# Chunk 14 back to summed products, tile 0's sums split, the fourth inverse run in chunk 11

**Profiler page.** How to read it: one execution, slowest core, us unless ns; L and a number is a source line. 1 busy time by engine, 2 the same in 40 slices (tenths; PEclk the granted TensorE clock), 3 DMA queues, 4 the chain that set the end, 5 groups by cost and what they waited for, 6 DMA issues and landing times.

```text
span 1207.5 us, 22116 instructions
## 1 busy us (share of the span) xinstructions
PE 1177.0 (97%) x7802; PEld 1060.3 (88%) x7802; DVE 925.7 (77%) x1341; ACT 813.9 (67%) x1330; POOL 272.8 (23%) x283
## 2 busy tenths in 40 slices
PE   8998999999999999999999999999999999999997
PEld 5666899999999999999989889999999999999997
DVE  4777877878778787787886567787777878777776
ACT  2466666665666656666565477887788778778876
POOL 6675544334443344431200000000000000000000
PEclk9999999999999999999999999999999999999999
DMA  9882011202112122020001730101001000001100
GB/s 284 275 221 83 23 44 53 97 36 75 44 53 96 44 66 82 15 88 18 1 19 35 290 128 1 36 35 35 1 34 34 18 16 34 34 0 34 36 18 18
DMA packets 37908, 77.12 MB, mean 64 GB/s; under 512 B 3392, under 2 KB 24640, under 8 KB 37184
## 3 DMA queue, kind: packets, MB, share of 16 engines
q1 hardware_dynamic: 37824, 76.02, 19.1%
HBM read 45.86 MB, written 30.15 MB: 63 GB/s over the span
## 4 chain that ended last, share of the span: by engine, by line
PE 91%; DVE 4%; issue 2%; ACT 1%; DMA 1%; POOL 0%; SPq 0%; DVEq 0%; ACTq 0%
PE bank L553 21%; PE bank L555 21%; PE bank L554 21%; PE bank L750 6%; PE bank L749 6%; PE bank L748 6%; PE bank L486 2%; PE bank L527 2%; PE bank L515 2%; PE bank L497 2%; DVE h L1203 1%; DVE h_lo L1208 1%; DMA f<-filt 1%; PE bank L746 1%; DVE h L1189 1%
## 5 line engine op out<-in xcount | busy, mean ns | idle before, releaser
L553 PE MATMUL bank<-xn_hi,gv_hi 128*128 128x250 f32 (+1 forms) x1008 | 284.4, 282 | 3.0 <-ACT h L844 1.6
L554 PE MATMUL bank<-xn_lo,gv_hi 128*128 128x250 f32 (+1 forms) x1008 | 281.7, 279 | 0.0
L555 PE MATMUL bank<-xn_hi,gv_lo 128*128 128x250 f32 (+1 forms) x1008 | 280.8, 279 | 0.0
L989 ACT CAST rt_hi<-right 128x750 fp32r<-128x750 f32 (+1 forms) x192 | 177.5, 930 | 81.5 <-DVE right L1267 51.3
L1275 DVE TENSOR_TENSOR rt_lo<-right,rt_hi 128x750 fp32r<-128x750 f32 (+1 forms) x192 | 204.7, 1072 | 25.5 <-ACT rt_hi L989 21.4
L553 PEld LDWEIGHTS bank<-xn_hi,gv_hi 128*128 128x128 f32 x1008 | 190.0, 188 | 11.3 <-ACT h L844 1.8
L554 PEld LDWEIGHTS bank<-xn_lo,gv_hi 128*128 128x128 f32 x1008 | 190.4, 189 | 7.6
L555 PEld LDWEIGHTS bank<-xn_hi,gv_lo 128*128 128x128 f32 x1008 | 190.8, 189 | 0.0
L750 PE MATMUL bank<-rt_hi,out_both 128*128 128x250 f32 (+1 forms) x672 | 187.9, 280 | 0.0
L749 PE MATMUL bank<-rt_lo,out_both 128*128 128x250 f32 (+1 forms) x672 | 187.1, 278 | 0.0
L875 ACT CAST h_hi<-h 128x500 fp32r<-128x500 f32 (+1 forms) x144 | 88.3, 613 | 142.9 <-DVE h L1196 90.1
(11 more groups left out here) (125 smaller groups left out, 2169.1 us busy)
## 6 DMA issues: line engine op xcount, KB each, us to landing
out_both<-wrec SPq DMA_DIRECT2D x8, 896.0 KB, 8.2
x_ring<-x SPq DMA_DIRECT2D x16, 384.0 KB, 8.5
f<-filt SPq DMA_DIRECT2D x8, 768.0 KB, 11.5
by_j<-w_b SPq DMA_DIRECT2D x4, 1536.0 KB, 6.3
z_ring<-by_j SPq DMA_DIRECT2D x32, 192.0 KB, 4.1
mid<-staged SPq DMA_DIRECT2D x20, 250.0 KB, 2.3
yin<-mid SPq DMA_DIRECT2D x10, 500.0 KB, 3.6
out<-staged SPq DMA_DIRECT2D x20, 250.0 KB, 2.1
```

The lines of the kernel that those rows point to most:

```text
L553: nc.tensor.matmul(acc, hi, xh, start=first, stop=False, skip_group_check=shared)
L554: nc.tensor.matmul(acc, hi, xl, start=False, stop=False, skip_group_check=shared)
L555: return nc.tensor.matmul(acc, lo, xh, start=False, stop=final, skip_group_check=shared)
L989: nc.scalar.copy(rt_hi[p % 2][:, a0:a1, 0:h], right[p % 2][:, a0 + 1:a1 + 1, 0:h]).then_inc((rh1_done, rh2_done)[part], 1)
```

**Timings so far.**

- time, median of three: 1210.76 us
- profiled execution: time / span: 1209.25 us / 1207.5 us
- TensorE busy: 1177.0 us (97%)
- VectorE busy: 925.7 us (77%)
- ScalarE busy: 813.9 us (67%)
- GpSimd busy: 272.8 us (23%)
- chain that ended last: PE 91%, DVE 4%, issue 2%, ACT 1%, DMA 1%

**Task.**

```python
def _attn_ref(x, filt_r, filt_i):               # x: (2, 3008, 256)
    X = np.fft.rfft(x, axis=1)
    Y = X * (filt_r + 1j * filt_i)[None, :, :]
    return np.fft.irfft(Y, n=x.shape[1], axis=1).astype(np.float32)

def _moe_ref(x, w_gate, w_val, w_out, rms_g):   # x: (6016, 256), inner width 1536
    rms = np.sqrt(np.mean(x * x, axis=-1, keepdims=True) + 1e-06)
    xn = x / rms * rms_g
    g = xn @ w_gate
    return (g * (1.0 / (1.0 + np.exp(-g))) * (xn @ w_val) @ w_out).astype(np.float32)

def _moe2_ref(x, w_in, w_out, s, b):            # inner width 2048
    r = np.maximum(x @ w_in, 0.0)
    return ((s * (r * r) + b) @ w_out).astype(np.float32)
# reference: attention-like filter, then _moe_ref, then _moe2_ref
```

**Patch.**

- step4 of the fourth run (second half of run 1) moves from chunk 12 to chunk 11; the copy and the squares of tile 0 move with it on ScalarE.
- Tile 0's row sums: GpSimd adds the two squares and splits the sum in a high and a low part, as in the other tiles; TensorE multiplies the parts with the fp32r ones, in chunk 12 and not 13. The square root moves to the end of chunk 12.
- VectorE's inverse of tile 0 is in two parts, around the first half of chunk 13's products.
- Chunk 14 has row-swapped products and a sum on GpSimd again; only chunk 15 is direct, and its second half uses bank 7 instead of bank 6.
- The lists of all four engines are reordered around that; two weight mixes go from chunk 13 to behind chunk 15's products.

```diff
--- before.py
+++ after.py
@@ -291,9 +291,6 @@
 
         def sq_of(t):
             return sq1 if t == 1 else sq[t % 2]
-
-        def direct(q):
-            return {ALL - 2: spec, ALL - 1: prod}[q]
 
         def is0(t, n=0):
             return isinstance(t, int) and t <= n
@@ -502,11 +499,15 @@
 
             def step3_direct(q, dp):
 
+                b = 7 if dp else 6
                 pe.wait_ge(swapped_in, 32)
                 pe.wait_ge(p_done, 6 * q + 3 * dp + 3)
-                pe.wait_ge(w_done, 2 * q + dp)
-                nc.tensor.matmul(bank[6][:, 0:COLS], tabs[:, TB3:TB4], direct(q)[:, dp, 0], start=True, stop=False)
-                nc.tensor.matmul(bank[6][:, 0:COLS], swapped[:], direct(q)[:, dp, 1], start=False, stop=True).then_inc(s3_mm, 1)
+                if dp:
+                    pe.wait_ge(y_done, 6)
+                else:
+                    pe.wait_ge(w_done, 2 * q)
+                nc.tensor.matmul(bank[b][:, 0:COLS], tabs[:, TB3:TB4], prod[:, dp, 0], start=True, stop=False)
+                nc.tensor.matmul(bank[b][:, 0:COLS], swapped[:], prod[:, dp, 1], start=False, stop=True).then_inc(s3_mm, 1)
 
             def step3(q, dp):
                 pe.wait_ge(spec_done, 2 * q + dp + 1)
@@ -531,16 +532,12 @@
             def sums(t):
                 b = 7 if t <= 1 else 6
                 cols = slice(0, 2 * half2(t))
+                pe.wait_ge(ssl_done, t + 1)
                 if t == 0:
-                    pe.wait_ge(ones_set, 1)
-                    pe.wait_ge(sq_first, 2)
                     pe.wait_ge(y_done, 4)
-                    nc.tensor.matmul(bank[b][:, cols], ones[:], sq[0][:, 0, cols], start=True, stop=False)
-                    nc.tensor.matmul(bank[b][:, cols], ones[:], sq[0][:, 1, cols], start=False, stop=True).then_inc(sum_mm, 1)
-                    return
-                pe.wait_ge(ssl_done, t)
-                if t == 1:
+                elif t == 1:
                     pe.wait_ge(y_done, 6)
+                    pe.wait_ge(w_done, 2 * ALL)
                 elif t == 2:
                     pe.wait_ge(w_done, 2 * ALL)
                 else:
@@ -645,28 +642,28 @@
                     step4(1, 0)
                 if q == 11:
                     step4(0, 1)
-                if q == 12:
-                    step4(1, 1)
                 if q == 13:
-                    sums(0)
-                if q == 14:
                     step4(2, 0)
                 step3(q - 1, 0)
                 step1(q + 1, 0)
                 step1(q + 1, 1)
+                if q == 11:
+                    step4(1, 1)
+                if q == 12:
+                    sums(0)
                 step3(q - 1, 1)
             step2(ALL - 1)
             step4(2, 1)
-            step3_direct(ALL - 2, 0)
-            step3_direct(ALL - 2, 1)
             open1(0)
+            step3(ALL - 2, 0)
+            step3(ALL - 2, 1)
             sixth(0)
             fifth(0)
             step3_direct(ALL - 1, 0)
             step3_direct(ALL - 1, 1)
             open1(1)
+            seventh(0)
             sums(1)
-            seventh(0)
             close1(0)
             sixth(1)
             fifth(1)
@@ -772,9 +769,10 @@
             def w_out_copy(q, dp):
                 b, n = q // CHUNKS, q % CHUNKS
                 a.wait_ge(s3_mm, 2 * q + dp + 1)
+                last = 7 if q == ALL - 1 and dp else 6
                 n, d0 = n * HALVES // CHUNKS, (2 * n + dp) * PAIRS * HALVES % P
                 nc.scalar.copy(w_fft[b][:, n, :, d0:d0 + PAIRS * HALVES],
-                               bank[6][:, 0:COLS].rearrange("p (d j) -> p j d", j=NJ)).then_inc(w_done, 1)
+                               bank[last][:, 0:COLS].rearrange("p (d j) -> p j d", j=NJ)).then_inc(w_done, 1)
 
             def copy_y(s, half):
 
@@ -897,27 +895,26 @@
                     copy_y(1, 0)
                 if q == 11:
                     copy_y(0, 1)
-                if q == 12:
+                if q == 13:
+                    copy_y(2, 0)
+                w_out_copy(q - 1, 0)
+                u_out(q + 1, 0)
+                u_out(q + 1, 1)
+                if q == 11:
                     copy_y(1, 1)
                     square_first(0, 0)
-                if q == 13:
+                    square_first(0, 1)
+                w_out_copy(q - 1, 1)
+                if q == 12:
                     root(0)
-                if q == 14:
-                    copy_y(2, 0)
-                w_out_copy(q - 1, 0)
-                if q == 12:
-                    square_first(0, 1)
-                u_out(q + 1, 0)
-                u_out(q + 1, 1)
-                w_out_copy(q - 1, 1)
                 if q == 10:
                     gv_high(0)
                     gv_high(1)
                 if q == 11:
-                    gv_high(2)
                     a.wait_ge(ones_set, 1)
                     nc.scalar.activation(spare[:, 0:1], ones[:, 0:1], ACT.Sqrt)
                 if q == 12:
+                    gv_high(2)
                     gv_high(3)
                 if q == 13:
                     gv_high(4)
@@ -926,24 +923,24 @@
                 if q == 14:
                     dn_high(2)
                     dn_high(3)
-                    gv_high(5)
+            xn_high(0, 0)
+            xn_high(0, 1)
             copy_y(2, 1)
-            xn_high(0, 0)
-            w_out_copy(ALL - 2, 0)
-            xn_high(0, 1)
-            w_out_copy(ALL - 2, 1)
-            xn_high(0, 2)
             square_first(1, 0)
             square_first(1, 1)
             keep1(0)
+            w_out_copy(ALL - 2, 0)
+            xn_high(0, 2)
+            w_out_copy(ALL - 2, 1)
+            gv_high(5)
             keep2(0)
             dn_high(4)
+            dn_high(5)
             w_out_copy(ALL - 1, 0)
-            dn_high(5)
             w_out_copy(ALL - 1, 1)
             keep1(1)
+            keep3(0)
             root(1)
-            keep3(0)
             silu(0, 0)
             silu(1, 0)
             high(0, 0)
@@ -1107,14 +1104,11 @@
             def products_direct(q, dp):
 
                 dve.wait_ge(s2_mm, q + 1)
-                if q == ALL - 2:
-                    dve.wait_ge(s3_mm, 2 * (q - 2 + dp) + dp + 1)
-                else:
-                    dve.wait_ge(spec_done, 2 * (q - 2) + dp + 1)
+                dve.wait_ge(spec_done, 2 * (q - 1) + dp + 1)
                 xs = bank[2 + 2 * (q % 2) + dp]
                 f, cols = f_tiles[q % CHUNKS], slice(dp * COLS, (dp + 1) * COLS)
-                nc.vector.tensor_tensor(direct(q)[:, dp, 0], xs[:, 0:COLS], f[:, 0, cols], ALU.mult).then_inc(p_done, 1)
-                nc.vector.tensor_tensor(direct(q)[:, dp, 1], xs[:, 0:COLS], f[:, 1, cols], ALU.mult).then_inc(p_done, 2)
+                nc.vector.tensor_tensor(prod[:, dp, 0], xs[:, 0:COLS], f[:, 0, cols], ALU.mult).then_inc(p_done, 1)
+                nc.vector.tensor_tensor(prod[:, dp, 1], xs[:, 0:COLS], f[:, 1, cols], ALU.mult).then_inc(p_done, 2)
 
             def gv_mix(j, n):
 
@@ -1215,29 +1209,34 @@
                 cols = slice(0, 2 * half2(t))
                 nc.vector.tensor_scalar(staged[t % 2][:, 1, cols], bank[5][:, cols], 1.0, None, ALU.mult).then_inc(y1_dve, 1)
 
-            for q in range(ALL - 2):
+            for q in range(ALL - 3):
                 products(q, 0)
                 if q >= 6:
                     gv_mix((q - 6) // 2, 2 * (q % 2))
                 products(q, 1)
                 if q >= 6:
                     gv_mix((q - 6) // 2, 2 * (q % 2) + 1)
-            invert(0, 0, 1)
-            products_direct(ALL - 2, 0)
-            products_direct(ALL - 2, 1)
+            invert(0, 0, 2)
+            products(ALL - 3, 0)
+            invert(0, 1, 2)
+            products(ALL - 3, 1)
             for k in range(HALVES):
                 normalise(0, k)
             xn_mixed(0, 0)
             xn_mixed(0, 1)
             xn_low(0)
+            products(ALL - 2, 0)
             xn_mixed(0, 2)
             xn_mixed(0, 3)
+            products(ALL - 2, 1)
             xn_low(1)
             xn_low(2)
             xn_low(3)
             products_direct(ALL - 1, 0)
             products_direct(ALL - 1, 1)
             sum11(0)
+            for n in range(2, 4):
+                gv_mix(3, n)
             dn_low(0)
             sum11(1)
             sum22(0)
@@ -1429,8 +1428,8 @@
                 nc.gpsimd.tensor_tensor(sq[t % 2][:, :, 0:2 * half2(t)], cols, cols, ALU.mult).then_inc(sq_done, 1)
 
             def square_sum(t):
-                if t == 1:
-                    gp.wait_ge(sq_first, 4)
+                if t <= 1:
+                    gp.wait_ge(sq_first, 2 * t + 2)
                 else:
                     gp.wait_ge(sq_done, t - 1)
                 s0, s1 = (sq_of(t)[:, k, 0:2 * half2(t)] for k in range(HALVES))
@@ -1439,11 +1438,11 @@
             def square_split(t):
                 cols = slice(0, 2 * half2(t))
                 hi, lo = ss_of(t)
-                gp.wait_ge(ss_done, t)
```

(17 more changed lines are left out.)

**Estimate beforehand.** TensorE was taken as the limit except from 88 to 113 us, where it waits on ScalarE and VectorE. Savings up to 4 to 5 us mostly become a wait, sum -0.2 us: 1210.6 us, range 1208.2 to 1212.4.

**Outcome.** New time over old: 1.0036, so close to no change.

The changed kernel takes 1214.15 us (median of 20 runs, 1210.67 to 1217.18), the kernel before in the same comparison 1210.24 us. The ratio is 1.0036, 95% interval [1.0026, 1.0046]: about 4.4 us slower (1210.24 x 0.0036). Measured again in a later series the ratio was 1.0035 [1.0018, 1.0052].

A forecast was written before the change was run, and what follows sets the result against it.

The forecast's parts named there:

- the change acts in the seam alone: From about 88 to 113 us TensorE waits on ScalarE and VectorE; only there it acts, worth a few microseconds at most.
- The saving on TensorE: Tile 0's sum 1.3 us less, chunk 14 another 1.4; with waits partly filled, up to 4 to 5 us of TensorE time.
- most of it became a wait: In the seam the saved work mostly becomes a wait: sum -0.2 us, give or take one or two.
- A long wait of TensorE: The first tile's second block needs the bank of chunk 14's second half free, so TensorE stands from 91.5 to 95 us.
- The step that failed: After the wait, TensorE arrives at the second tile step near 103 us, before 102.5.
- The cast of the mixed blocks: The 1.04 us cast, behind a copy that follows the first tile's second block, moves from 95.2 to about 97.1 us.
- the first SiLU: After the second tile step, it starts near 107.7 us, against 107.51 before.
- The way to a gain that was named: Chunk 14's products end near 92 us, the stall vanishes, SiLU starts 2.6 us earlier: 1208.1 us.

**Why the prediction was wrong.**

The forecast was 1210.6 us, no change, with a range up to 1212.4; measured were 1214.15 us and a ratio of 1.0036. The main cause is chunk 14, whose products are summed on GpSimd again. With chunk 14 alone put back, to four early products on VectorE and two multiplications per half with no sum, the kernel took 1209.89 us, ratio 1.0006 [0.9996, 1.0016]; all other parts of the change were in it. They cost 1.9 us at most and bring 0.5 us at most, by the ends of that interval. In the changed kernel chunk 14's products stand behind the normalisation of tile 0; TensorE waits 3.83 us for their bank, comes out of the wait at half clock, and meets a VectorE that is slower beside GpSimd. No one of these accounts for the time: with the wait filled the ratio was 1.0041 and 1.0017 in two series, with the products early but still summed 1.0029.

- That the change acts in the seam alone held. From chunk 15's second transform to the opening of the second tile step it was 13.85 us before and 18.51 after; from there to the first product of the down projection 10.76 and 10.89.
- The saving on TensorE (1.3 us for tile 0's sum, 1.4 for chunk 14) was taken out, but as the forecast said, most of it became a wait. Of the sum nothing is left even at chunk 15: from chunk 11's to chunk 15's second transform it was 23.44 us before, 23.71 after. The sum went from 1.8 to 0.6 us, but TensorE now meets waits of 0.25 us for GpSimd's split and 0.68 us for chunk 15's input. These are 0.93 of the 1.5 us that are missing (1.23 saved, 0.27 lost instead); the rest stays open.
- A long wait of TensorE, for the bank of chunk 14's second half of products, was forecast from 91.5 to 95 us. It came, for that reason, from 92.3 to 96.1 us. Of the 1.1 us by which it ended late 0.62 are a pair of mixes on VectorE beside GpSimd's sum, 1.56 us instead of 0.94.
- **The step that failed is what came behind that wait.** The forecast had TensorE at the second tile step "near 103 us", 8 us after the end of the wait; it arrived at 106.86, 10.73 us after it. The sum counted every later duration as it was in the kernel before, and two things were left out of it.
  - The clock. From 96 to 104 us the granted clock is 0.50; in the kernel before it was 1.00 from 76 to 120 us, where the longest wait was 1.59 us. The second block and the first half of chunk 14's multiplication, which stood on the path to the cast, took about twice their time, and the sixth and fifth block together 2.7 us instead of 1.5. With 30 extra matmuls, whose results nothing reads, put in the wait, the clock stayed at 1.00 there, and from the end of the wait to the second tile step it was 8.53 us in one trace and 8.52 in another, against 10.73 and 9.74 without. The times agree only roughly: 1211.86 us beside 1214.66 for the changed kernel in the same series, but in another series with these matmuls the ratio to the kernel before was 1.0041 [1.0027, 1.0056], no better than without them. In the traces 1.2 to 2.2 us are the clock's; how much of the 4.4 us of time is, stays open. The Trainium skill, "TensorE: Matmul & The Clock Gate", section "What's actually happening", says that a clock gate halves TensorE's rate according to how busy it has been; the trace agrees, with its 0.50 behind the wait and 1.00 with the extra matmuls.
  - VectorE beside GpSimd. The last two low parts of tile 0 took 2.27 us instead of 1.29, while GpSimd worked on weights; before it was idle until 97.4 us. With chunk 14 moved early again but still summed, two mixes, a low part and two more mixes took 2.52, 1.61 and 2.24 us. With GpSimd held still meanwhile they took 0.76, 0.68 and 0.94, as in the kernel before, and from chunk 15's second transform to the second tile step it was 12.40 us instead of 16.82. The direct products, which read a bank and one tile in SBUF, kept their 0.55 us with GpSimd busy. The Trainium skill, "SBUF — State Buffer", section "SBUF: two separate sides", has a rule for this: an instruction of VectorE with two SBUF inputs and one of GpSimd that reads SBUF take a shared pair of ports in turn, each for its whole length. These rows agree with it.
- The cast of the mixed blocks was forecast at 97.1 us and came at 99.47, with the first SiLU at 111.96 instead of 107.7. Its place behind chunk 14's copy was rightly seen as a cost, but with the cast alone moved ahead of the copy the second tile step opened 18.48 us after chunk 15's second transform, for 18.51. Together with the extra matmuls it was 14.55, and even then TensorE next stood 2.05 us for GpSimd's split sum, and the kernel took 1212.29 us, ratio 1.0036.
- The way to a gain that was named, products of chunk 14 in time, was tried in both forms. Early and with no sum it gave 1.0006, no gain. Summed and early, with a quiet GpSimd, it opened the second tile step 1.45 us sooner than before and still took 1212.68 us, ratio 1.0028 [1.0017, 1.0039]: the postponed weight splits made TensorE wait 2.69 us later on, and its clock fell there.

Left open: how the 4.4 us divide exactly between clock, order and ports, since in these runs they hide each other. Not tried: giving GpSimd's weight splits to another engine, or putting its fourth weight split and its mixes ahead of chunk 14's sums, before which it stood idle for 3.62 and 2.00 us in the changed kernel.

**What to carry to other kernels.**

A seam that is ordered by hand has an engine whose short idle times look like waste and are not: GpSimd's 6.55 us of idle time before were what kept VectorE's operations short. Before matrix work is taken off TensorE, or work is handed to GpSimd, ask what then stands beside VectorE's operations with two SBUF inputs, and how long the longest wait of TensorE becomes. A wait forecast in a sum needs a price for what runs after it: work behind a wait of 3.8 us was at half clock for 8 us here.

**What the runs showed of the hardware.**

- The clock fell around waits shorter than 3.83 us as well. In one execution of the kernel with extra matmuls TensorE had worked without a gap from 76 us, waited 1.55 us for chunk 15's input, worked again for 1.5 us, and then had half clock for some 3 us (granted clock 1.00 from 84 to 85 us, 0.69 in the next, 0.50 to 88, 0.61 to 89, 1.00 after). With chunk 14 summed but early it waited 1.65 us and worked 1.7 us, and the clock fell at the start of the next wait of 2.98 us; it was 0.51 over the 4 us from 96. In the kernel before and in the one with chunk 14 put back, waits of up to 1.93 us left it at 1.00. So in these runs the length of one wait does not tell whether the clock falls.
- The same wait gave the half clock at different moments: in one trace of the changed kernel it began 2 us into the wait of 3.83 us (0.70 from 94 to 95 us, 0.50 after), in another about 0.2 us after that wait had ended at 97.8 (0.99 from 97 to 98 us, 0.50 after).
- The clock did not come back with the work: in the changed kernel TensorE worked most of the time from 96.1 us on, and full clock returned between 104 and 105 us; in the second trace it worked from 97.8, and full clock returned again between 104 and 105 us.
- VectorE's operations with two SBUF inputs took up to 3.3 times as long beside GpSimd (0.76 us for two mixes alone, 2.52 beside weight splits), and those of GpSimd changed too (1.00 us for a sum beside products that read a bank, 1.56 beside the normalisation).
